# Attention with a top-32 mask, routing and two feed-forward networks: the threshold check moved into the attention block, the last pair's rows issued one block later

### Which function is being tuned?

```python
scores = q @ k.T / sqrt(64)              # 4 batches x 8 heads, 576 x 576
kth = 32nd largest of each row
attn = softmax(where(scores >= kth, scores, -1e9))
x = (attn @ v) laid out as rows          # 2304 tokens x 512
e_idx = argmax(x @ w_gate + modality_bias[modality_id])   # 8 experts
x = gate * (relu(x @ w1[e_idx]) @ w2[e_idx])              # 512 -> 1024 -> 512
h = x @ w_in; s = h * softmax(h)                          # 512 -> 1024
out = layernorm(s) * g_ln @ w_out
```

### Which lines change?

The operations of `check_quick` are appended to VectorE's stream in `attend_quick`, behind its last tile, and its one transpose is put into TensorE's stream ahead of the values product of the last tile. The block `check_quick` no longer exists. SyncE issues the rows of the last pair at the start of `stage_b`; those of the pair before it stay in `attend_quick`.

```diff
             attend_quick(nc, q_t, k_t, v, v_g, bank, ident, x_all, locals())
-            check_quick(nc, bank, ident, bounds, again)
             attend_again(nc, q_t, k_t, v, v_g, bank, ident, x_all, locals())
...
# attend_quick, sync
-            for i in range(PAIRS - 2, PAIRS):
-                sp.wait_ge(out_saved, (i + 1) * NT)
-                rows_to_dram(sp, x_all, g["x_rows"], i, g["rows_out"])
+            sp.wait_ge(out_saved, (PAIRS - 1) * NT)
+            rows_to_dram(sp, x_all, g["x_rows"], PAIRS - 2, g["rows_out"])
# attend_quick, vector
-            dve.wait_ge(kept, TILES)
+            dve.wait_ge(picked, TILES)
+            bounds = g["bounds"]
+            dve.tensor_reduce(row_low[:, :], bounds[:, :, :].rearrange("p b t -> p (b t)"), AX.X, ALU.min).then_inc(check_step, 1)
...
+            dve.tensor_tensor(row_fine[:, :], row_low[:, :], in_range[:, :], ALU.mult).then_inc(check_step, 1)
+            dve.wait_ge(low_turned, 1)
+            dve.tensor_reduce(all_low[:, 0:1], bank[0][0:1, 0, 0:P], AX.X, ALU.min).then_inc(check_step, 1)
...
+            dve.tensor_copy(g["again"][:, :], all_low[:, 1:2]).then_inc(check_step, 1)
+            dve.wait_ge(check_step, 9)
# attend_quick, tensor
+            pe.wait_ge(check_step, 6)
+            pe.wait_ge(saved, TILES)
+            pe.transpose(bank[0][0:1, 0, 0:P], row_fine[:, :], ident[:, :]).then_inc(low_turned, 1)
             values(TILES - 1, (TILES - 1) % WRAP)
# attend_again, scalar, in the part that is jumped over
-                act.wait_ge(g["rows_out"], 3 * PAIRS * 16)
+                act.wait_ge(g["rows_out"], ROWS_OUT - 3 * 16)
# stage_b, sync
+            rows_to_dram(sp, x_all, x_rows, PAIRS - 1, g["rows_out"])
             sp.wait_ge(experts_ready, 1)
```

More of the change, by code:

```diff
@@ L163, in rows_to_dram @@
                      x_all[h * TAIL:(h + 1) * TAIL, i, FULL, h * HW:(h + 1) * HW]).then_inc(done, 16)
[L166 to L202, removed]
 def attend_quick(nc, q_t, k_t, v, v_g, bank, ident, x_all, g):
@@ L233, in attend_quick @@
         zeros = sb("zeros", [1, XW])
+        row_low = sb("row_low", [P, 1])
+        digits = sb("digits", [P, TILES], I32)
+        digits_f = sb("digits_f", [P, TILES])
+        row_digits = sb("row_digits", [P, 1])
+        in_range = sb("in_range", [P, 1])
+        row_fine = sb("row_fine", [P, 1])
+        all_low = sb("all_low", [1, 2])
         mod_f = sb("mod_f", [P, TOK_T])
@@ L238, in attend_quick @@
         zero_set, prepared = sem("zero_set"), sem("prepared")
+        check_step, low_turned = sem("check_step"), sem("low_turned")
         win_loaded, wout_loaded = sem("win_loaded"), sem("wout_loaded")
@@ L519, in _ @@
                 step(t, t % WRAP, rest=t >= 0, chain=0 <= t + 2 < TILES, chunks=t + 3 < TILES)
-            dve.wait_ge(kept, TILES)
+            dve.wait_ge(picked, TILES)
+            bounds = g["bounds"]
+            dve.tensor_reduce(row_low[:, :], bounds[:, :, :].rearrange("p b t -> p (b t)"), AX.X, ALU.min).then_inc(check_step, 1)
+            dve.tensor_scalar(digits[:, :], bounds[:, 1, :].bitcast(I32), MANTISSA, None, ALU.bitwise_and).then_inc(check_step, 1)
+            dve.wait_ge(check_step, 2)
+            dve.tensor_copy(digits_f[:, :], digits[:, :]).then_inc(check_step, 1)
+            dve.wait_ge(check_step, 3)
+            dve.tensor_reduce(row_digits[:, :], digits_f[:, :], AX.X, ALU.max).then_inc(check_step, 1)
+            dve.wait_ge(check_step, 4)
+            dve.tensor_scalar(in_range[:, :], row_digits[:, :], float(MANTISSA), None, ALU.is_lt).then_inc(check_step, 1)
+            dve.wait_ge(check_step, 5)
+            dve.tensor_tensor(row_fine[:, :], row_low[:, :], in_range[:, :], ALU.mult).then_inc(check_step, 1)
+            dve.wait_ge(low_turned, 1)
+            dve.tensor_reduce(all_low[:, 0:1], bank[0][0:1, 0, 0:P], AX.X, ALU.min).then_inc(check_step, 1)
+            dve.wait_ge(check_step, 7)
+            dve.tensor_scalar(all_low[:, 1:2], all_low[:, 0:1], LEAST, None, ALU.is_le).then_inc(check_step, 1)
+            dve.wait_ge(check_step, 8)
+            dve.tensor_copy(g["again"][:, :], all_low[:, 1:2]).then_inc(check_step, 1)
+            dve.wait_ge(check_step, 9)
         @block.tensor
```

### What does the profiler show before the change?

One profiled execution on the slowest core, in us unless ns is written; L12 is line 12 of the kernel. 1 busy time (PEld: TensorE's weight loads), 2 busy tenths in 40 slices (PEclk: granted clock), 3 DMA queues, 4 the chain that ended last, 5 costly groups with the idle time before them and its releaser, 6 DMA issues. The chain is left out here.

```text
span 1088.4 us, 20957 instructions
## 1 busy us (share of the span) xinstructions
PE 925.1 (85%) x6065; PEld 793.5 (73%) x6065; DVE 753.2 (69%) x3411; ACT 562.3 (52%) x1305; POOL 349.6 (32%) x380
## 2 busy tenths in 40 slices
PE   5888888888888888887148999999999999999985
PEld 3766666667666666676138988889898988889874
DVE  6999999999999999997543435253544435252532
ACT  5888888888888888886012212122112213221211
POOL 4444455554446655663020111111111111541101
PEclk9999999999999999999558999999999999999997
DMA  3024222111422221100122000101000002200000
GB/s 106 25 60 136 60 60 60 37 44 40 136 61 60 60 60 37 44 5 14 31 89 95 23 20 24 38 13 32 10 32 19 22 19 99 96 28 28 10 10 8
DMA packets 45963, 50.37 MB, mean 46 GB/s; under 512 B 24369, under 2 KB 32561, under 8 KB 45874
## 3 DMA queue, kind: packets, MB, share of 16 engines
q1 hardware_dynamic: 42514, 38.06, 12.0%
q0 software_dynamic: 3360, 11.30, 3.1%
HBM read 76.99 MB, written 10.63 MB: 81 GB/s over the span
## 5 line engine op out<-in xcount | busy, mean ns | idle before, releaser
L322 POOL TENSOR_TENSOR rests<-score,side 128x576 f32<-128x576 f32 x144 | 203.7, 1415 | 231.3 <-ACT side L382 231.3
L564 PE MATMUL bank<-v_sb,prob_t 128*128 128x146 f32 (+1 forms) x1440 | 232.5, 298 | 0.0
L459 DVE MAX8 cand<-score 128x8 f32<-128x72 f32 x1152 | 227.9, 223 | 0.0
L564 PEld LDWEIGHTS bank<-v_sb,prob_t 128*128 128x128 f32 (+1 forms) x1440 | 195.3, 190 | 21.6 <-issue 0.3
L547 PE MATMUL bank<-ident,prob 128*128 128x128 f32 x720 | 114.2, 286 | 84.6 <-DVE prob L503 83.4
L547 PEld LDWEIGHTS bank<-ident,prob 128*128 128x128 f32 x720 | 78.5, 143 | 134.7 <-DVE prob L503 134.1
L382 ACT ACTIVATE side<-score,bounds 128x576 f32<-128x576 f32 x144 | 112.0, 777 | 40.1 <-DVE bounds L498 39.9
L503 DVE SCALAR_TENSOR_TENSOR prob<-score,bounds,prob 128x576 f32<-128x576 f32 x144 | 115.3, 801 | 0.1
L535 PE MATMUL bank<-k_sb,q_sb 64*128 64x288 f32 (+1 forms) x576 | 112.1, 434 | 3.0 <-ACT score L374 3.0
L393 ACT ACTIVATE prob<-score,neg_max 128x576 f32<-128x576 f32 x144 | 109.6, 761 | 0.3 <-ACT neg_max L388 0.2
L475 DVE MAX8 top<-rests 128x8 f32<-128x576 f32 x144 | 107.0, 743 | 0.7 <-POOL rests L322 0.7
(11 more groups left out here) (177 smaller groups left out, 1839.5 us busy)
## 6 DMA issues: line engine op xcount, KB each, us to landing
raw<-w SPq DMA_DIRECT2D x22, 2048.0 KB
vg_sb<-v_g SPq DMA_DIRECT2D x16, 328.0 KB, 3.7
q_sb<-q_t SPq DMA_DIRECT2D x16, 320.0 KB, 3.1
x_rows<-x_all SPq DMA_DIRECT2D x16, 292.0 KB
k_sb<-k_t SPq DMA_DIRECT2D x16, 288.0 KB, 3.8
v_sb<-v SPq DMA_DIRECT2D x32, 128.0 KB, 2.3
raw<-w_in SPq DMA_DIRECT2D x1, 2048.0 KB, 9.0
raw<-w_out SPq DMA_DIRECT2D x1, 2048.0 KB, 9.3
```

What stands on the lines that cost most here:

```text
L322: pool.tensor_tensor(rests[:, s % 2, :], score[:, s % SB, :], side[:, s % 2, :], ALU.mult).then_inc(rested, 1)
L459: ins = dve.max(cand[:, sa % 2, 8 * n:8 * n + 8], score[:, sa % SB, n * CW:(n + 1) * CW])
L564: ins = pe.matmul(out_ps[s % 2], prob_t[0:k, s % 2, c, :], v_sb[s // NT][0:k, c, :], start=(c == 0), stop=(c == KC - 1))
```

### How fast was the old version?

| | us |
|---|---|
| time, median of three | 1089.71 |
| the profiled execution: its time, its span | 1090.29, 1088.4 |
| last instruction of `attend_quick` that counts as busy ends (ScalarE) | 516.38 |
| SyncE has issued the last pair's rows | 517.97 |
| first and last instruction of `check_quick` | 518.67, 521.34 (its end) |
| first instruction of `stage_b` | 527.17 |
| `stage_b` overwrites `x_all` for the first time (line 1079) | 543.46 |
| first instruction of `stage_c` | 555.96 |
| DRAIN at the end of the `attend_again` block: SyncE, ScalarE, GpSimd, VectorE | 523.2, 525.9, 526.7, 526.8 |

### What did the forecast say?

No engine was taken to be at its limit: serial blocks each wait for the slowest stream before. Stage B was to begin at 522.4 instead of 527.17 us, so 1089.71 - 4.7 gives 1085.0 us, range 1083.4 to 1087.0.

### What happened to the run time?

The kernel now needs 0.5% less time.

The kernel took 1085.26 us after the change, median of six runs (1083.44 to 1086.38), against 1090.38 us before it (six runs, 1088.38 to 1090.94). The ratio is 0.995, with a 95% interval of 0.994 to 0.9961: 5.1 us are gained. The profiled execution of after has a span of 1082.7 us, against 1088.4.

The account below looks back on a forecast made before the run.

Parts of the forecast that it names:

- the routing stage would begin 4.7 us earlier: Stage B start: block ends with ScalarE at about 516.6 us, plus 5.83 us, so 522.4 instead of 527.17.
- The transpose was given 0.2 us of delay to the last product: TensorE, end of attention: the check's transpose puts off the last product by an estimated 0.2 us, at most 0.37 us.
- 5.83 us were taken to be left between the last work and the routing stage: Between attention and stage B: barrier, reading the flag and the jump are needed and keep their 5.83 us.
- the check ends hidden ahead of the last save: VectorE, end of attention: the three small operations behind the transpose end near 515.5 us, ahead of ScalarE's last save.
- nothing gives the gain back: Stage B onward: last pair's rows are waited for only about 16 us in; the stage moves as a whole, 4.7 us.
- 1.6 were forecast: SyncE, start of stage B: the last pair's rows need 1.6 us to issue, beside VectorE's chain.
- The strongest case against: Jump before stage B costs more without a small block before it; if 5.83 us doubled, time 1090.8 us.
- the late rise of the clock that the prediction feared: Stage C: a later rise of TensorE's clock, or smaller growth of the jump's cost, could eat one or two microseconds.

### Why was the prediction right?

The main cause, shown by the two parts run alone: two pieces of work stood one behind the other between ScalarE's last save in attention and the blocks that follow, SyncE's issue of the last pair's rows and then the check with its barrier, and both now run beside other engines' work. Moving the check alone brought the routing stage (`stage_b`) 2.95 us nearer to ScalarE's last save, moving the issue alone 1.98 us, both together 5.22 us. The kernel's time went from 1090.38 to 1085.26 us.

- It was forecast that the routing stage would begin 4.7 us earlier and the time be 1085.0 us. It began 5.16 us earlier, and the time was 1085.26 us. That the two times lie within 0.3 us is in part luck: the forecast was taken off 1089.71 us, the median of three runs, and the median of six is 1090.38, so 4.7 us off that would have given 1085.7. The gain itself was 5.1 us instead of 4.7. The mechanism was right, and two terms of the sum were a little too careful. The transpose was given 0.2 us of delay to the last product, and it cost none. And 5.83 us were taken to be left between the last work and the routing stage, where 5.57 were found. The 5.83 of before were counted from the check's last operation on VectorE, and from it to the flag's read 0.45 us passed; now ScalarE is last, and it is 0.24 us. The rest of that stretch, from the flag's read on, took 5.3 to 5.6 us in all six traces (one each of before, after, each of the two parts alone, the change with an empty block where the check's stood, and the change with the check's transpose behind the last product).
- That the check ends hidden ahead of the last save held: it ended at 515.16 us, the save at 516.44. The transpose's place is what hides it. With the transpose behind the last product VectorE ended 0.36 us after ScalarE, and the flag was read 0.6 us later.
- That nothing gives the gain back held. The last pair's rows, issued in the routing stage, took SyncE 2.3 us beside VectorE's chain (521.96 to 524.25) where 1.6 were forecast, without a cost: the wait for them, 16 us into the stage, ended at once. The routing stage took 28.79 us before and 28.80 after.
- The strongest case against was that the jump over the slow way costs more when no small block stands ahead of it. It didn't: from the flag's read to the routing stage 5.4 us passed before and 5.3 after, and 5.5 with an empty block put ahead. In this stretch every engine loads the flag (0.47 to 0.56 us), works out the condition, and jumps; then TensorE's branch lasts 3.43 us after the change, 3.87 before it and 3.67 to 4.07 in the four other runs:

```profile
L586 PEldq COMPARE_BRANCH  x1: 3429/3429/3429, 517.6 to 517.6; - x1
```

- The other engines' branches took 0.05 to 0.06 us, and SyncE reached the block's end 0.5 us after its own. But ScalarE, GpSimd and VectorE came to the block's end only 3.3 to 4.1 us after theirs too, before and after the change. What the trace has in that time is instruction traffic. From the DMA view of after, 516 to 522.1 us (busy share in tenths in 40 slices of 0.15 us; then queue, packets, MB, share):

```profile
DMA  0000000000000002170000000000000000000600
...
q8 instruction: 2, 0.03, 2.4%
q14 instruction: 5, 0.04, 2.2%
```

  The Trainium skill, page "Runtime: NRT & Kernel Launch", section "Instruction fetch mechanics", says that a taken branch whose target lies outside the fetched window has to wait for a DMA fetch of the target. The rows agree with that in part: after the branches (517.5 to 517.7 us) five instruction packets start at 518.4 to 518.7 us and are done by 519.8. But GpSimd, after SyncE the first engine to come to the block's end, comes only at 521.1 us, and what fills the 1.3 us between stays open. None of this was tested by a run, and most of it was there before the change too: five packets at 523.5 to 525.3 us, ScalarE as the first after SyncE at the block's end at 525.9.
- The profiled spans differ by 5.7 us, 0.5 more than the routing stage's shift. That lies in the last stage: from its first product of hidden values to its last copy of results on VectorE it took 510.2 us before and 509.7 after, and between 509.3 and 510.4 us in all six traces. The granted TensorE clock rises from 1.2 to 2.4 GHz some 2.9 to 5.8 us after that first product, 4.5 us before the change and 3.1 after, in no order that follows the edits (5.8 us with the issue moved alone, 3.0 with the check moved alone). The 0.5 us are therefore not put down to the change, and the late rise of the clock that the prediction feared for this stage did not come.

### What carries over to other kernels?

Where blocks stand one behind the other, ask of each which engine ends last and with what: a few small operations or a DMA's issue there cost their full length, here 5 us in all, though no engine is near its limit. Move such work to an engine that is already idle before the barrier, or into the next block beside its chain, and put the one operation that another engine must lend to it ahead of that engine's own last work. Then count the gain from barrier to barrier, and look whether the stages behind move as they are; here they did, the routing stage within 0.02 us and the last one within 0.5.

### What did the runs show of the hardware?

- A transpose of a 128x1 operand, put between two running products, cost TensorE nothing measurable (3.28 us from the start of the products to the saves with it and without it), though its row shows 0.27 us: its weight load, 0.08 us, began while the products ahead of it were still running.
- A block with no work, between two others, put off the flag's read by about 0.3 us. Reading a flag and jumping over an untaken part took 5.3 to 5.6 us in six traces, of which TensorE's branch was 3.4 to 4.1 us. The 0.3 us come from one trace of each kernel.
- SyncE's two smaller issues took 1.16 us together when nothing else ran, and 1.86 to 2.44 us at the start of the routing stage, beside VectorE's first operations (four traces). It made no difference here; why was not tried.
